# Unit 0 one level ahead of unit 1 in the first chunk of linear attention, and x split piece by piece between feed-forward layers

### What does this kernel compute?

```python
f = 1.0 / (1.0 + np.exp(-f_logit))            # q, k, v, f_logit: (4, 8, 768, 48)
for t in range(S):
    state = f[:, :, t, :, None] * state + np.einsum('bhd,bhe->bhde', k[:, :, t], v[:, :, t])
    y[:, :, t] = np.einsum('bhd,bhde->bhe', q[:, :, t], state)
x = y.transpose(0, 2, 1, 3).reshape(3072, 384)
h = x @ w_in                                  # (384, 2048)
x = np.where(h > 0.0, h, np.exp(np.minimum(h, 0.0)) - 1.0) @ w_out
h = np.maximum(x @ moe2_w_in, 0.0)
out = h * h @ moe2_w_out
```

### What was edited?

In chunk 0, unit 0 runs one level ahead of unit 1 on TensorE, VectorE and GpSimd, and its transposes, values and new state are placed around the last level of unit 1. The table of masks is loaded two transfers earlier, and ScalarE converts level 0 of it before the others. Loads and splits of the first feed-forward weights (w1) and the gates of chunk 1 have new places. For chunk 0, `values` and `last_column` use 64-column tiles where two 32-column ones stood side by side: 12 tiles in place of 16 for each half and batch entry, and 8 in place of 12. The level-0 product of chunk 1, and its updates on VectorE, move behind the first feed-forward product. In the feed-forward layers, x for the next chunk is split with one block ahead of the last high part and two behind it, VectorE makes the last low part ahead of its x split, and TensorE waits for one block of the high part of x at a time.

```diff
@@ -382,29 +383,29 @@
         sp.wait_ge(s_zero, 4)
         sp.wait_ge(*level(s_mm, 0, 0, 0))
         load_padded_v(0, 0)
+        load_gates(1, 0)
         sp.wait_ge(*level(s_mm, 0, 0, 1))
         load_v(0, 0)
-        sp.wait_ge(*level(s_mm, 0, 1, 1))
+        sp.wait_ge(*level(s_mm, 0, 0, 2))
         load_weights(range(0, 2))
-        sp.wait_ge(*level(s_mm, 0, 0, 2))
-        load_gates(1, 0)
+        load_gates(1, 1)
+        sp.wait_ge(*level(s_mm, 0, 0, 3))
+        load_weights(range(2, 5))
         sp.wait_ge(*level(s_mm, 0, 1, 2))
-        load_weights(range(2, 5))
-        sp.wait_ge(*level(s_mm, 0, 0, 3))
-        load_gates(1, 1)
-        sp.wait_ge(*level(s_mm, 0, 1, 3))
-        load_weights(range(5, 8))
+        load_weights(range(5, 7))
         sp.wait_ge(*level(s_mm, 0, 0, 4))
-        load_weights(range(8, 11))
-        sp.wait_ge(*level(s_mm, 0, 1, 4))
-        load_weights(range(11, 12))
-        load_q(1, 0)
-        sp.wait_ge(*level(s_mm, 0, 0, 5))
-        load_k(1, 0)
-        sp.wait_ge(*level(s_mm, 0, 1, 5))
-        load_weights(range(12, 16))
         load_v(0, 1)
         load_padded_v(0, 1)
+        sp.wait_ge(*level(s_mm, 0, 1, 3))
+        load_weights(range(7, 9))
+        sp.wait_ge(*level(s_mm, 0, 0, 5))
+        load_weights(range(9, 11))
+        sp.wait_ge(*level(s_mm, 0, 1, 4))
+        load_weights(range(11, 13))
+        load_q(1, 0)
+        sp.wait_ge(*level(s_mm, 0, 1, 5))
+        load_k(1, 0)
+        load_weights(range(13, 16))
         sp.wait_ge(s_last, 2)
         load_weights(range(16, 18))
         load_q(1, 1)
@@ -592,41 +593,46 @@
         act.dma_start(keys_of(0, 0)[:, 0:W], qk[0, :, W:2 * W]).then_inc(s_k_in[0], 16)
         act.dma_start(keys_of(0, 0)[:, W:2 * W], qk[1, :, W:2 * W]).then_inc(s_k_in[0], 16)
         act.dma_start(gate[:, 0, 0:W], fl[0, :, :]).then_inc(s_f[0], 16)
+        act.dma_start(mask_words, mask_d).then_inc(s_mask_in, 16)
         act.dma_start(keys_of(0, 1).rearrange("p (u n) -> p u n", u=UB),
                       qk[UB:2 * UB, :, W:2 * W].rearrange("u p n -> p u n")).then_inc(s_k_in[1], 16)
         act.dma_start(gate[:, 1, :].rearrange("p (u n) -> p u n", u=UB),
                       fl[UB:2 * UB, :, :].rearrange("u p n -> p u n")).then_inc(s_f[1], 16)
-        act.dma_start(mask_words, mask_d).then_inc(s_mask_in, 16)
         act.wait_ge(s_warm, 1)
         nc.scalar.activation(warm[:, 0:1], e[:, 0, 0:1], ACT.Sigmoid)
         gates(0, 0, True)
         act.wait_ge(s_mask_in, 16)
-        for half in range(2):
-            rows = slice(HP * half, HP * half + HP)
-            nc.scalar.activation(
-                mask[rows, :, :].rearrange("p l (x t) -> p l x t", x=X),
-                mask_words[rows].rearrange("p (l i x t) -> p l i x t", l=MASKED, i=2, x=1)[:, :, half, :, :]
-                .to_broadcast([HP, MASKED, X, 32]), ACT.Copy).then_inc(s_mask, 1)
+        for levels in (slice(0, 1), slice(1, MASKED)):
+            for half in range(2):
+                rows = slice(HP * half, HP * half + HP)
+                n = levels.stop - levels.start
+                nc.scalar.activation(
+                    mask[rows, levels, :].rearrange("p l (x t) -> p l x t", x=X),
+                    mask_words[rows].rearrange("p (l i x t) -> p l i x t", l=MASKED, i=2, x=1)[:, levels, half, :, :]
+                    .to_broadcast([HP, n, X, 32]), ACT.Copy).then_inc(s_mask, 1)
         gates(0, 1, True)
+        gates(1, 0, True)
         split_weights(range(0, 2))
-        gates(1, 0, True)
-        split_weights(range(2, 5))
         gates(1, 1, True)
         nc.scalar.activation(warm[:, 1:2], warm[:, 0:1], ACT.Exp)
+        split_weights(range(2, 5))
         take4(0, 0)
+        split_weights(range(5, 7))
+        take5(0, 0)
         take4(0, 1)
-        split_weights(range(5, 8))
-        take5(0, 0)
+        take6(0, 0)
+        split_weights(range(7, 8))
         take5(0, 1)
-        split_weights(range(8, 10))
-        take6(0, 0)
+        split_weights(range(8, 9))
+        krow_copy(0, 0)
         take6(0, 1)
-        krow_copy(0, 0)
+        split_weights(range(9, 11))
         krow_copy(0, 1)
-        split_weights(range(10, FIRST_SPLIT))
+        split_weights(range(11, 13))
         for i in range(2):
             act.wait_ge(s_wlo[i], STAGED // 2)
         first_x_split()
+        split_weights(range(13, FIRST_SPLIT))
         first_period()
         second_period()
         for c in range(2, NC):
@@ -722,9 +728,11 @@
 
         keep_last(0, 0)
         keep_last(0, 1)
-        for l in range(2, LEVELS - 1):
-            k_update(0, 0, l)
+        k_update(0, 0, 2)
+        for l in range(2, LEVELS - 2):
+            k_update(0, 0, l + 1)
             k_update(0, 1, l)
+        k_update(0, 1, LEVELS - 2)
         keep_last(1, 0)
         first_period()
         second_period()
@@ -798,7 +806,7 @@
             else:
                 dve.wait_ge(*taken(c, h, l))
             if l < 2 and not past(c, h, 2):
-                dve.wait_ge(s_mask, 2)
+                dve.wait_ge(s_mask, 2 * l + 2)
                 dve.wait_ge(s_zero, 2)
             w = 1 << l
             dst = scores(h).rearrange("p j x t -> p j (x t)") \
@@ -911,8 +919,10 @@
 
         def first_period():
             activate(1, 0)
+            own_updates(1, 0, 0)
+            low(1, 0)
+            rest(1, 0, 0)
             split_weights(split_at(1, 0))
-            low(1, 0)
             own_updates(1, 0, 1)
             rest(1, 0, 1)
             activate(1, 1)
@@ -989,32 +999,38 @@
         for which in "YA":
             for h in range(2):
                 nc.vector.memset(pair(0, h, which)[:, :, 0:X * 32], 0.0).then_inc(s_psum, 1)
-        for h in range(2):
-            q_update(0, h, 0)
-            own_k_update(0, h, 0)
-            double(0, h, 0)
-            take(0, h, 0)
-        for l in range(1, EARLY):
-            for h in range(2):
-                q_update(0, h, l)
-                if l == 1:
-                    own_k_update(0, h, 1)
-                double(0, h, l)
-            for h in range(2):
-                take(0, h, l)
-        for l in range(EARLY, LEVELS - 1):
-            for h in range(2):
-                q_update(0, h, l)
-                double(0, h, l)
+        def updates(h, l):
+            q_update(0, h, l)
+            if l < 2:
+                own_k_update(0, h, l)
+            double(0, h, l)
+
+        updates(0, 0)
+        take(0, 0, 0)
+        updates(0, 1)
+        updates(1, 0)
+        take(0, 0, 1)
+        for l in range(2, EARLY):
+            updates(0, l)
+            take(0, 1, l - 2)
+            updates(1, l - 1)
+            take(0, 0, l)
+        updates(0, EARLY)
+        take(0, 1, EARLY - 2)
+        updates(1, EARLY - 1)
+        updates(0, EARLY + 1)
+        take(0, 1, EARLY - 1)
+        updates(1, EARLY)
         own_k_update(0, 0, LEVELS - 1)
+        updates(1, EARLY + 1)
+        split_weights(range(2))
         own_k_update(0, 1, LEVELS - 1)
-        split_weights(range(12))
+        split_weights(range(2, 6))
         state_update(0, 0)
+        split_weights(range(6, 12))
         state_update(0, 1)
+        first_x_split()
         split_weights(range(12, FIRST_SPLIT))
-        first_x_split()
-        own_updates(1, 0, 0)
-        rest(1, 0, 0)
         first_period()
         second_period()
         for c in range(2, NC):
@@ -1140,11 +1164,31 @@
...
+        def wide_shares(j):
+
+            def tiles(a):
+                first, n = 3 * a + j, 32 if (3 * a + j) % 2 else 64
+                return [(a, *divmod(32 * i, P), n, 32 * i - 96 * a) for i in range(first, first + 2, n // 32)]
+            return [tiles(j) + tiles(j + 2), tiles(1 - j) + tiles(3 - j)]
+
+        def wide_values(c, h, z):
+            for i, j in ((0, 0), (0, 1), (1, 0), (1, 1)):
+                for a, m, at, n, channel in wide_shares(j)[i]:
+                    own, far = X * j + 2 * a + z, 2 * X + PAIRS * j + a
+                    for u in range(UB):
+                        rows = slice(HP * (1 - u), HP * (2 - u))
+                        blocks = PT[rows, h % 2, own:far + 1:far - own, :] if z == 0 else PT[rows, h % 2, own, :]
+                        last = nc.tensor.matmul(
+                            pair(c, h, "Y")[at:at + n, u, m * CELL + HP * z:m * CELL + C],
+                            vz[rows, h % 2, z, a, channel + 32 * j:channel + 32 * j + n], blocks,
+                            start=(z == 1 and (i, j) == (0, 0)), stop=(z == 0 and (i, j) == (1, 1)),
+                            skip_group_check=True)
+            return last
 
         def new_state(c, h):
 
@@ -1264,8 +1308,9 @@
 
         def first_period():
             feed(1, 0, (1,))
+            product(1, 0, 0)
+            feed(1, 0, (3,))
             product(1, 0, 1)
-            feed(1, 0, (3,))
             feed(1, 0, (4, 5))
             product(1, 0, 2)
             feed(1, 0, (6, 7))
@@ -1308,20 +1353,21 @@
```

(69 more changed lines are left out.)

### What did one profiled run look like?

One profiled execution on the slowest core, in us unless ns is written; L12 is line 12 of the kernel. 1 busy time (PEld: TensorE's weight loads), 2 busy tenths in 40 slices (PEclk: granted clock), 3 DMA queues, 4 the chain that ended last, 5 costly groups with the idle time before them and its releaser, 6 DMA issues.

```text
span 980.6 us, 27742 instructions
## 1 busy us (share of the span) xinstructions
PE 951.8 (97%) x11732; PEld 785.7 (80%) x11732; DVE 503.7 (51%) x742; ACT 391.2 (40%) x680; POOL 245.3 (25%) x197
## 2 busy tenths in 40 slices
PE   5789999999999999999999999999999999999998
PEld 4777878788888888778878878888888888888897
DVE  5878586565756666563326653343343343433432
ACT  2735634344434444343444453242332332423322
POOL 2201235353635455454423542000000000000000
PEclk9999999999999999999999999999999999999999
DMA  6743322303130321211003322002020020020110
GB/s 202 219 126 94 106 82 73 97 4 99 41 93 23 79 83 51 61 50 51 2 2 105 97 81 74 0 7 59 1 49 15 0 60 5 7 58 0 17 16 33
DMA packets 85868, 56.90 MB, mean 58 GB/s; under 512 B 53760, under 2 KB 78080, under 8 KB 85760
## 3 DMA queue, kind: packets, MB, share of 16 engines
q1 hardware_dynamic: 82912, 43.87, 16.8%
q10 hardware_dynamic: 2848, 11.44, 3.3%
HBM read 45.84 MB, written 9.44 MB: 56 GB/s over the span
## 4 chain that ended last, share of the span: by engine, by line
PE 90%; DVE 4%; issue 3%; ACT 2%; DMA 1%; POOL 0%; ACTq 0%; DVEq 0%; POOLq 0%
PE ps L1575 8%; PE ps L1576 8%; PE ps L1580 8%; PE ps L1599 7%; PE ps L1595 7%; PE ps L1596 7%; PE ps L1192 6%; PE ps L1080 5%; PE ps L1194 5%; PE ps L1215 5%; PE ps L1201 5%; PE ps L1217 5%; PE ps L1221 5%; PE ps L1142 2%; PE ps L1097 1%
## 5 line engine op out<-in xcount | busy, mean ns | idle before, releaser
L1520 DVE TENSOR_TENSOR g<-g 128x512 f32<-128x512 f32 x96 | 66.9, 697 | 246.7 <-ACT g L1437 246.1
L1437 ACT ACTIVATE g<-ps 128x512 f32<-128x512 f32 x112 | 67.0, 598 | 277.7 <-PE ps L1580 273.4
L669 POOL TENSOR_TENSOR glo<-g,ghi 128x512 fp32r<-128x512 f32 x65 | 90.7, 1396 | 196.3 <-ACT ghi L505 196.3
L852 DVE SCALAR_TENSOR_TENSOR g<-e,g 128x512 f32<-128x512 f32 x80 | 60.3, 753 | 140.9 <-ACT g L499 140.9
L1575 PE MATMUL ps<-xhi,wts 128*128 128x512 f32 x336 | 131.0, 390 | 0.7 <-ACT xhi L490 0.7
L1576 PE MATMUL ps<-xhi,wts 128*128 128x512 f32 x336 | 130.9, 390 | 0.0
L1595 PE MATMUL ps<-ghi,wts 128*128 128x512 f32 x294 | 114.5, 389 | 0.0
L1596 PE MATMUL ps<-ghi,wts 128*128 128x512 f32 x294 | 114.4, 389 | 0.0
L498 ACT ACTIVATE e<-ps 128x512 f32<-128x512 f32 x80 | 47.9, 598 | 165.3 <-PE ps L1201 163.4
L1192 PE MATMUL ps<-xhi,wts 128*128 128x512 f32 x240 | 98.8, 412 | 0.2 <-ACT g L499 0.2
L1580 PE MATMUL ps<-xlo,wts 128*128 128x512 f32 x336 | 94.5, 389 | 0.0
(11 more groups left out here) (128 smaller groups left out, 1548.1 us busy)
## 6 DMA issues: line engine op xcount, KB each, us to landing
raw<-w SPq DMA_DIRECT2D x52, 192.0 KB, 2.5
q<-qk SPq DMA_DIRECT2D x22, 256.0 KB, 4.6
gate<-fl SPq DMA_DIRECT2D x10, 512.0 KB, 5.3
k<-qk SPq DMA_DIRECT2D x10, 512.0 KB, 3.7
x<-xo ACTq DMA_DIRECT2D x6, 768.0 KB, 3.3
xs<-x ACTq DMA_DIRECT2D x6, 768.0 KB, 4.3
v<-vn SPq DMA_DIRECT2D x11, 384.0 KB, 3.4
out<-PT SPq DMA_DIRECT2D x240, 16.0 KB, 1.4
```

Source lines behind the costliest of these rows:

```text
L669: nc.gpsimd.tensor_tensor(out=glo[:, f % 2, :], in0=g[:, f % 2, :], in1=ghi[:, f % 2, :].bitcast(F32), op=ALU.subtract).then_inc(s_glo, 1)
```

### What were the times without the change?

| what | value |
|---|---|
| median time | 984.77 us |
| time of the profiled execution | 982.4 us |
| its span | 980.6 us |
| TensorE busy | 951.8 us (97%) |
| VectorE, ScalarE, GpSimd busy | 503.7 us, 391.2 us, 245.3 us |
| TensorE busy in 0 to 55 us of the span | 38.4 us |
| VectorE busy in 15 to 35 us | 20.0 us |
| granted TensorE clock in 50 to 55, 55 to 60, 60 to 65 us | 0.93, 0.73, 1.00 |
| first feed-forward product | at 55.55 us |
| chain that ended last, by engine | PE 90%, DVE 4%, issue 3%, ACT 2%, DMA 1% |

### What was predicted before the run?

TensorE, busy 97% of the span, was the bound, with VectorE the limit before the feed-forward products; 3 + 2.5 + 1 + 0.5 + 0.5 - 1.5 + 1 = 7 us, from 984.8 to 978 us, range 973 to 983.5.

### Faster or slower?

The kernel after takes 982.29 us (median of 8 runs, 979.69 to 982.75), the kernel before on the same chip 985.97 us (8 runs, 984.55 to 987.95). The medians differ by 3.7 us. The profiled executions lie much closer, 981.71 us against 982.4 us. That trace of the kernel before is a lucky one, faster than all eight timed runs, so the two traces alone can't carry the whole difference. In its first 55 us TensorE is busy for 36.3 us, not for the 38.4 us of the table of the profile before.

The account below looks back on a forecast made before the run.

Parts of the forecast that it names:

- The early table: Start of chunk 0: masks loaded two loads earlier, VectorE's first predicated copy at about 11.5 us, not 14.39 us; 3 us less.
- Overlap of the units' last stages: End of chunk 0 on TensorE: unit 0's transposes and values, about 4 us, run while unit 1 finishes; 2.5 us less.
- fewer value matmuls: Values of chunk 0 on TensorE: wide values drop a quarter of these matmuls; 1 us less for two units.
- Level 0 of chunk 1 behind the first hidden product: First feed-forward steps: a 1.6 us product moves to where TensorE waits 0.2 us; 0.5 us less, against 1.5 us of new waits.
- the waits on VectorE that were forecast: First feed-forward steps: 3.3 us of VectorE work now lies between low part 0 and activation 1; 1.5 us of new waits.
- The clock: Granted clock was 0.73 in 55 to 60 us; a denser stretch ahead may give back 0.5 us.
- The boundaries: Feed-forward chunk boundaries: TensorE waits 0.7 us for glo and 0.7 us for xhi; the pieces save 1 us.

### Why the direction was right and the size twice too large

The forecast was 978 us from 984.8 us, 7 us less, in a range of 973 to 983.5 us. The kernel after takes 982.29 us against 985.97 us: 3.7 us less by the medians, 4.3 us by the ratio of 0.9956 (95% interval 0.9945 to 0.9968). So it got faster, as forecast, but by half of what was forecast; the time lies near the slow end of the range, and a gain of 0.44% falls under "within 0.5%", which had a chance of 0.27, and not under "faster by over 0.5%", which had 0.66.

**The main cause** is the table of masks loaded early together with the new order of chunk 0 (unit 0 one level ahead of unit 1), a pair that pays only together, plus the reordered x split at the feed-forward boundaries. With the boundaries alone the kernel took 984.39 us against 986.25 us (ratio 0.9984, 1.6 us; 1.9 us by the medians). The rest, 2 to 3 us, needs both parts of the pair: with the whole change but the table late, the kernel fell back to 986.1 us against 986.25 us (ratio 1.0002, where the whole change has 0.9956), and the early table in the old order gave a ratio of only 0.9986 (0.9972 to 0.9999). Not shown is which part of the new order carries it: no run has the lead of unit 0 without the wider tiles, the moved weight splits and the moved levels of chunk 1.

**The early table, forecast at 3 us with VectorE's work behind it unchanged.** The first masked copy did start 3.4 us earlier (10.96 us for 14.39 us). The failed step is that this would be passed on, with VectorE as the limit up to 40 us. In the old order VectorE then waited 3.01 us for the level-0 product of unit 1 and stood where it had stood, at 15.52 us. In the new order the updates and the next copy of unit 0 fill that gap, but the last key update of chunk 0 starts only 1.7 us earlier (38.06 us for 39.74 us): between the two VectorE stands idle for 3.3 us in place of 1.9 us, and the last of these waits, 1.18 us, is for the last score product of unit 1, which TensorE starts only behind the transposes of unit 0 and a copy by ScalarE. The forecast treated the table and the new order as two terms to add; they are one.

**Overlap of the units' last stages and fewer value matmuls, forecast at 2.5 us and 1 us.** From that last key update to TensorE's first work for chunk 1 the trace shows 13.5 us (38.06 to 51.55) in place of 14.2 us (39.74 to 53.93): 0.7 us. Four things stand against the forecast. First, the values of unit 0 now run earlier, while TensorE is still slow: 3.38 us for 96 records, against 2.20 us for 128 records before. The eight transposes ahead of them take 1.94 us, those of the next chunk 1.09 us, and in both traces like products speed up only between 42 and 45 us. Second, the new state of unit 1 was put behind its values, so the chain new state, copy on VectorE, last column, copy on ScalarE, hidden product runs bare, with TensorE idle for 1.27 and 1.08 us; with the new state between the two halves of the values the first wait went and 0.65 us of the stretch came back. Third, at the faster rate the wide values of unit 1 take 2.04 us where the narrow ones took 2.09 us in two pieces: a quarter fewer matmuls, hardly less time. Fourth, a term that the forecast left out: the last columns, also in wider tiles, went from 96 records in 1.22 us to 64 records in 2.42 us. In the kernel with the late table, with the granted clock at 1.00 but for their last 0.1 us, they take 2.30 us, so about 1.1 us of it is no matter of the clock. They stand in the same bare chain. No run takes the wider tiles back alone.

**Level 0 of chunk 1 behind the first hidden product, forecast at 0.5 us gained and 1.5 us lost.** The direction was right and the size too small. With levels 0 and 1 put back, the traces show 2.1 us less from the values of unit 0 to slice 8 of chunk 1 (the ninth block of 128 hidden columns). Of this the stretch from slice 2 to slice 8 is the same in every trace: 35.6 us in all five with the levels in their old places, 36.7 to 37.2 us in all three with them moved. The loss is of another kind than the waits on VectorE that were forecast. From 57 us to slice 8 TensorE waits for VectorE once in the kernel after, for 0.70 us at a place where it waited 0.78 us before, and 0.98 us of the loss is a stall put down to issue in the middle of a product. The product had also covered the copy of x (1.08 us). The medians (ratios 0.9975 and 0.9956, with wide intervals) don't separate the two kernels.

**The clock, forecast to give back 0.5 us.** It gave nothing back that the traces show. In the kernel after the granted clock falls to 0.50 at 50 us, 1.5 us ahead of the first hidden product, and that product takes 4.1 us (51.55 to 55.66). In the first trace of the kernel before it took 3.2 us (55.55 to 58.79), but in the second, with a granted clock of 0.50 from 54.5 to 61 us, 4.1 us as well (57.09 to 61.22). The two idle stretches of over 1 us ahead of the product aren't shown to be the cause: with levels 0 and 1 put back the second one is gone, and the clock still falls at 50 us.

**The boundaries, forecast at 1 us.** They gave 1.5 us in the traces and 1.6 us by the ratio. TensorE had two waits of 0.7 us there, and one of 0.3 us is left. At the start of the second feed-forward layer alone the stretch around the listed wait of 0.7 us got 1.2 us shorter (8.32 us for 9.51 us).

**What stays open.** At slice 8 of chunk 1 the kernel after is 0.3 us ahead of the first trace of the kernel before, and 1.1 us ahead of the mean of the four traces with the old order (102.14 us); with 1.5 us at the boundaries that is 2.6 us of the 3.7 us. The remaining microsecond lies within what one trace scatters (4 us between slice 8 of chunk 1 and chunk 5, over the same program), and no trace isolates it.

### What carries over to other kernels?

An early arrival is worth what the next thing in the engine's fixed order can use: ask what the engine waits for next once the first wait is gone, and treat a new order and the earlier input that feeds it as one term. When a stage is moved forward, price it at the rate that TensorE has at its new place, and check that it didn't cover a copy at the old one. Fewer matmuls aren't less time when their tiles get wider: read the time of the whole group before and after. With effects of a few microseconds in a thousand, compare two points between which the kernels do the same work, since two traces of one kernel here lie 5.5 us apart.

### What did the runs show of the hardware?

The recorded clock of the first 40 us is not to be trusted alone. Windows of the kernel after, then of the kernel with the new state between the values:

```profile
35.00:40.00 5.00, 4.51 (x110) 3.52 (x117) 3.82 (x7) 4.44 (x8) 0.91 (x1) 0.50 0.84 247
```

```profile
35.00:40.00 5.00, 3.97 (x102) 3.41 (x100) 3.19 (x6) 3.18 (x7) 1.54 (x1) 1.00 0.86 243
```

One says 0.50 and the other 1.00, but the eight transposes of unit 0 take 1.94 us and 1.97 us in these traces, and the values 3.38 us in both. Eight such transposes take 1.09 us later in both traces. So by its durations TensorE ran at the lower of its two levels, 1.2 GHz and not 2.4 GHz, in both, and by the same sign in the kernel before, whose record says 1.00 (transposes of 1.94 and 1.92 us at 39.6 and 41.3 us). The durations of like instructions tell the two levels apart. The Trainium skill, page "TensorE: Matmul & The Clock Gate", section "Seeing it yourself", warns that the throttle events in a trace have been seen to be unreliable; this case agrees.

Wider tiles cost the last columns time: with the granted clock at 1.00, 61 records of 32 columns take 0.74 us in the kernel before, and 31 records that begin with 64 columns take 1.07 us in the kernel after, with the late table and with levels 0 and 1 put back. What makes them slower, no run here shows.

TensorE also stalls for 0.5 to 2.3 us in the middle of a run of like products, where the program has no wait. Several of these stalls sit at the same matmul in different traces: after 21 of the 64 records of one level-5 product in all four kernels with the new order (0.57 to 1.20 us), and after 61 of the 96 records of the last columns in all four traces with the old one (1.77 to 2.32 us). They move when the order of the program moves. The profile calls them issue; what they wait for, no run here shows.
